# Rows between the experts and the last stage: stored in tile order without holes, their token numbers beside them

## The edit

`y_rows` gets 128 more rows and a column for the token number. ScalarE's queue stores each tile's 128 rows with one direct DMA at row 128 * u minus the holes of the tiles before it, so that the next tile overwrites the holes. That start is computed once on VectorE from a product that counts the holes. The last stage takes the rows in that order; SyncE reads the token numbers back with 24 small loads, and GpSimd stores the outputs with indirect DMAs by token number. The loads of the last stage's first 512 rows wait only for the stores of all tiles but the last two; their transposes stand between the halves of the last tile's down products, and the products without use there (WARM_ROWS) are gone. `wout_raw` is in two halves to make room. In stage A, the end of the block loop is taken apart: the first tile's up products in quarters between the last block's work, the rank products of group 3 earlier, the second gather earlier, 8 and 6 products without use ahead of the last block's transposes of the probabilities, and some small work of the gates later.

```diff
-    y_rows = nc.dram_tensor("y_rows", [N, D], F32).ap()
+    y_rows = nc.dram_tensor("y_rows", [N + P, D + 1], F32).ap()
...
# SyncE
-        sp.wait_ge(y_stored, tiles * 16)
+        sp.wait_ge(y_stored, last_tile(sp, 1) * 16)
         settle(sp)
...
         load_x2_pair(0, range(TG))
+        for j in range(2):
+            load_wout(j)
+        sp.dma_start(win_tail_raw[:, :, :], w_in.rearrange("(c p) f -> p c f", p=P)[:, :, WA:D2]).then_inc(win_tail_in, 16)
+        sp.wait_ge(y_done, tiles + 1)
+        settle(sp)
         for j in range(2, 4):
             load_wout(j)
+        sp.wait_ge(y_stored, tiles * 16)
+        settle(sp)
         load_x2_pair(1, range(2))
+        for n in range(N // P):
+            sp.dma_start(out_tok[:, n:n + 1], y_rows[n * P:(n + 1) * P, D:D + 1], allow_slow_non_contiguous=True).then_inc(tok_in, 16)
         with sp.Fori(0, NG - 2) as g:
             load_x2_pair(g + 1, range(2, TG))
             load_x2_pair(g + 2, range(2))
-            for t in range(TG):
-                store_out(g, t)
...
# GpSimd
-        def scatter(u):
...
-            pool.indirect_dma_start(y_rows, bass.IndirectOffsetOnAxis(sidx[:, 0:1], 0), y_sb[:, :], None,
-                                    bounds_check=N - 1, oob_is_err=False).then_inc(y_stored, 16)
...
             gather(u)
-            scatter(u - 3)
+            pool.wait_ge(y_out, u - 2)
             pool.wait_ge(gate_in, 16 * (u - 2))
             settle(pool)
             fetch_gates(u - 2)
...
         ahead = 4
-        split_wout(0)
-        scatter(last_u)
-        for f in range(1, ahead):
+        pool.wait_ge(y_done, tiles + 1)
+        settle(pool)
+        for f in range(ahead):
             split_wout(f)
...
+        pool.wait_ge(tok_in, 16 * (N // P))
+        for g in range(NG):
+            for t in range(TG):
+                pool.wait_ge(*row_out(g, t))
+                pool.indirect_dma_start(out, bass.IndirectOffsetOnAxis(out_tok[:, g * TG + t:g * TG + t + 1].bitcast(I32), 0), out_sb[:, t, :], None,
+                                        bounds_check=N - 1, oob_is_err=False).then_inc(out_stored[t], 16)
+            for t in range(TG):
+                pool.wait_ge(out_stored[t], 16 * (g + 1))
+            pool.sem_inc(out_free, 1)
...
# ScalarE
+        def store_y(u):
+            at = act.value_load(start_tab[0:1, bass.ds(u, 1)], min_val=0, max_val=N)
+            act.wait_ge(y_out, u + 1)
+            act.wait_ge(tok_out, u + 1)
+            settle(act)
+            act.dma_start(y_rows[bass.ds(at, P), :], y_sb[:, :]).then_inc(y_stored, 16)
+
         def tile_step(u):
             relu(u)
...
             hT_hi_evac(u)
+            if isinstance(u, int):
+                act.wait_ge(start_tab_done, 1)
+            store_y(u - 1)
...
         for t in range(TG):
             x2T_hi_evac(t, 0, t)
+        store_y(last_tile(act))
...
# VectorE
         link(V.tensor_reduce(toff[:, :], tri[:, :, :], AX.X, ALU.add))
+        xT_lo_evac(1)
         own_ranks(IN_A)
...
         V.tensor_tensor(slot_hot[:, lo:hi, :], *slots_of(lo, hi), ALU.is_equal).then_inc(last_hot_done, 1)
-        xT_lo_evac(1)
...
+            V.tensor_copy(y_sb[:, D:].bitcast(I32), idx[:, bass.ds(u, 1)]).then_inc(tok_out, 1)
             dve.wait_ge(gate_in, 16 * u + 16)
-            V.tensor_scalar(y_sb[:, :], ps[:, CY, :], gate_col[:, :], None, ALU.mult).then_inc(y_out, 1)
+            V.tensor_scalar(y_sb[:, 0:D], ps[:, CY, :], gate_col[:, :], None, ALU.mult).then_inc(y_out, 1)
...
# TensorE
+                if n == NB - 1:
+                    for _ in range(LAST_FILL[half]):
+                        mm(ps[:, PPT0 + half, HH * QB:], ident[:, :], ident[:, :], start=True, stop=True, skip_group_check=True)
...
+        rank_products(IN_A - 1)
+        x_tile(0)
+        pv(NB - 1)
+        gate_products(NB - 2)
+        first_up(0, 0)
+        x_transposes(NB - 1)
+        first_up(0, 1)
+        gate_products(NB - 1)
+        first_up(1, 0)
+        rank_products(IN_A)
+        first_up(1, 1)
...
         pe.wait_ge(unit_tab_done, 1)
-        pe.wait_ge(load_tab_done, 1)
-        tiles = filled_tiles(pe)
-        last_u = last_tile(pe)
-        weights_of_last = weights_at(last_u)
+        mm(ps[0:1, PL, 0:TCOLS], ones_col[:, :], empty[:, :], start=True, stop=True, skip_group_check=True).then_inc(holes_done, 1)
...
-        run_tiles(pe, 2, 0, tiles, tile_step)
-        for part in range(2):
-            expert_down(last_u, *weights_of_last, part)
-
-
-        pe.wait_ge(y_out, tiles)
-        settle(pe)
-        pe.wait_ge(win_split, 2 * DC * (WA // WPIECE))
-
-        def products_of_win(times):
...
-        products_of_win(WARM_ROWS[0])
-
+        with pe.Fori(2, FILLED) as u:
+            tile_step(u)
+        pe.wait_ge(load_tab_done, 1)
+        tiles = filled_tiles(pe)
+        last_u = last_tile(pe)
+        weights_of_last = weights_at(last_u)
+        run_tiles(pe, None, 0, tiles, tile_step)
...
-        for t in range(TG):
-            x2_tile(0, t)
-        products_of_win(WARM_ROWS[1])
+        for part in range(2):
+            for t in range(part * TG // 2, (part + 1) * TG // 2):
+                x2_tile(0, t)
+            expert_down(last_u, *weights_of_last, part)
+        pe.wait_ge(win_split, 2 * DC * (WA // WPIECE))
         for f in range(LAG):
+            if f == 1:
+                pe.wait_ge(y_out, tiles)
+                settle(pe)
             up(f, f, 0, 0)
```

More of the change, by code:

```diff
@@ L58 @@
 FILL = {-1: 12, 0: 6}
+LAST_FILL = (8, 6)
 QK_SLOTS, V_SLOTS, X_SLOTS = 4, 4, 4
@@ L75 @@
 RANK_AT = NB * E
+SCAN = 32
 QKW = HH * (QB + KEYS)
@@ L157, in attention_moe_rational @@
     split_tab = sb("split_tab", [1, TCOLS], I32)
+    start_tab = sb("start_tab", [1, TCOLS], I32)
+    out_tok = sb("out_tok", [P, N // P])
+    empty = sb("empty", [P, TCOLS])
+    ones_col = sb("ones_col", [P, 1])
+    first_row = sb("first_row", [1, TCOLS])
+    holes = sb("holes", [1, 2, SCAN + TCOLS])
     idx = sb("idx", [P, TCOLS], I32)
@@ L300, in attention_moe_rational @@
     hT_lo = sbc("hT_lo", [P, FC, P], F32R)
-    y_sb = sbc("y_sb", [P, D])
+    y_sb = sbc("y_sb", [P, D + 1])
     gidx = sbc("gidx", [P, 1], I32)
-    sidx = sbc("sidx", [P, 1], I32)
     tidx = sbc("tidx", [P, 1], I32)
@@ L311, in sbd @@
         return sb(name, shape, dt, st_d)
+    x2T_hi = sbd("x2T_hi", [P, 2, DC, G], F32R)
+    x2T_lo = sbd("x2T_lo", [P, 2, DC, G], F32R)
+    wout_raws, wout_los = [], []
+    with ExitStack() as st_raw:
+        wout_raws.append(sb("wout_raw_a", [P, FD // 2, D], F32, st_raw))
+    wout_los.append(sbd("wout_lo_a", [P, FD // 2, D], F32R))
+    x2_raw = sbd("x2_raw", [P, 2, D])
+    out_sb = sbd("out_sb", [P, TG, D])
+    with ExitStack() as st_raw:
+        win_tail_raw = sb("win_tail_raw", [P, DC, D2 - WA], F32, st_raw)
+    win_tail_lo = sbd("win_tail_lo", [P, DC, D2 - WA], F32R)
     wout_hi = sbd("wout_hi", [P, FD, D], F32R)
     with ExitStack() as st_raw:
[L316 to L319, removed]
+        wout_raws.append(sb("wout_raw_b", [P, FD // 2, D], F32, st_raw))
+    wout_los.append(sbd("wout_lo_b", [P, FD // 2, D], F32R))
     win_tail_hi = sbd("win_tail_hi", [P, DC, D2 - WA], F32R)
-    x2_raw = sbd("x2_raw", [P, 2, D])
-    x2T_hi = sbd("x2T_hi", [P, 2, DC, G], F32R)
-    x2T_lo = sbd("x2T_lo", [P, 2, DC, G], F32R)
     num = sbd("num", [P, SLOTS, G])
@@ L373, in attention_moe_rational @@
     wout_split = sem("wout_split")
+    tok_in, out_free = sem("tok_in"), sem("out_free")
     x2_in, x2_first = [sem("x2_in0"), sem("x2_in1")], [sem("x2_first0"), sem("x2_first1")]
+    start_tab_done, rows_ready, holes_done, tok_out = sem("start_tab_done"), sem("rows_ready"), sem("holes_done"), sem("tok_out")
     x2T_done, x2T_hi_out, x2T_lo_out = sem("x2T_done"), sem("x2T_hi_out"), sem("x2T_lo_out")
@@ L399, in x2T_bank @@
     def x2T_bank(n, t):
-        return DH_ + t % 2 if isinstance(n, int) and 2 <= n < TG else DT + t % 2
+        return CH + t % 2 if isinstance(n, int) and 2 <= n < TG else DT + t % 2
     def h_bank(n, f):
@@ L574, in load_wout @@
             fs = slice(j * quarter, (j + 1) * quarter)
-            sp.dma_start(wout_raw[:, fs, :], wout_v[:, fs, :]).then_inc(wout_in[j], 16)
+            sp.dma_start(wout_raws[j // 2][:, j % 2 * quarter:(j % 2 + 1) * quarter, :], wout_v[:, fs, :]).then_inc(wout_in[j], 16)
         sp.wait_ge(h_done, tiles * 2)
-        settle(sp)
-        for j in range(2):
-            load_wout(j)
-        sp.wait_ge(y_done, tiles + 1)
         settle(sp)
@@ L586, in load_x2 @@
             if isinstance(n, int) and 2 <= n < TG:
-                sp.dma_start(out_sb[:, n, :], y_rows[bass.ds(row, P), :]).then_inc(x2_first[s], 16)
+                sp.dma_start(out_sb[:, n, :], y_rows[bass.ds(row, P), 0:D]).then_inc(x2_first[s], 16)
                 return
@@ L591, in load_x2 @@
                 settle(sp)
-            sp.dma_start(x2_raw[:, s, :], y_rows[bass.ds(row, P), :]).then_inc(x2_in[s], 16)
```

(103 more changed lines are left out.)

30 lines of the change are left out of this document (removed).

## What the kernel has to compute

```python
# attention in chunks of 32, context 16 before and 8 after, 8 memory keys: q, k, v are [4, 8, 768, 64]
attn_out = _attn_ref(q, k, v, mem_k, mem_v)
x = attn_out.transpose(0, 2, 1, 3).reshape(3072, 512)

# each token goes to one of 8 experts (top 1)
logits = x @ w_gate + modality_bias[modality_id]
e_idx = np.argmax(logits, axis=1)
gate_w = softmax(logits)[np.arange(N), e_idx]
for e in range(8):
    mask = e_idx == e
    out[mask] = gate_w[mask, None] * (np.maximum(x[mask] @ w1[e], 0.0) @ w2[e])   # F = 1024
x = out

# last stage: 512 -> 2048, a rational function of each value, 2048 -> 512
h = x @ w_in
g = (a[0] + a[1] * h + a[2] * h**2 + a[3] * h**3) / (1.0 + abs(b[0]) * abs(h) + abs(b[1]) * h**2 + 1e-6)
return g @ w_out
```

## Baseline

| what | before |
|---|---|
| median of 3 runs (lowest, highest) | 1053.0 us (1047.48, 1054.44) |
| the profiled execution: its time, its span | 1052.89 us, 1051.0 us |
| mean granted clock of TensorE | 0.989 |
| TensorE busy | 1025.2 us (98%) |
| VectorE, ScalarE, GpSimd busy | 721.9, 587.9, 232.1 us |
| chain that ended last | PE 88%, DVE 6%, issue 3%, DMA 2% |
| expert tiles (L1581: 208 transposes, 8 a tile) | 26 |
| one turn of the expert loop (spacing of L1581 in the chain of waits) | 12.25 us |
| the turn's end before the last up products (L1594 to L1571) | 475.26 us |
| `out<-out_sb` by SyncE, issue to landing, x24 | 2.1 us |
| `y_rows<-y_sb,sidx` indirect by GpSimd, x26 | 2.8 us |

### Its profile

One profiled execution on the slowest core, in us unless ns is written; L12 is line 12 of the kernel. 1 busy time (PEld: TensorE's weight loads), 2 busy tenths in 40 slices (PEclk: granted clock), 3 DMA queues, 4 the chain that ended last, 5 costly groups with the idle time before them and its releaser, 6 DMA issues.

```text
span 1051.0 us, 19418 instructions
## 1 busy us (share of the span) xinstructions
PE 1025.2 (98%) x5785; PEld 859.6 (82%) x5786; DVE 721.9 (69%) x1174; ACT 587.9 (56%) x1111; POOL 232.1 (22%) x357
## 2 busy tenths in 40 slices
PE   8999998899999999999999999999999999999998
PEld 5999987688888888887778888888888888888886
DVE  5899975542222432233499989888888988988886
ACT  5888861332222422233477666676666667667664
POOL 4445584333332223323245200000000000000000
PEclk9999978999999999999999999999999999999999
DMA  7787850511103311243410010011001001000101
GB/s 237 263 249 235 285 185 26 174 67 50 40 32 124 117 40 39 70 163 104 161 41 1 1 60 20 0 42 37 0 0 70 10 0 60 0 0 0 41 1 41
DMA packets 36635, 81.08 MB, mean 77 GB/s; under 512 B 6286, under 2 KB 7022, under 8 KB 36592
## 3 DMA queue, kind: packets, MB, share of 16 engines
q1 hardware_dynamic: 30496, 64.26, 18.5%
q0 software_dynamic: 6096, 16.27, 4.7%
HBM read 62.41 MB, written 19.41 MB: 78 GB/s over the span
## 4 chain that ended last, share of the span: by engine, by line
PE 88%; DVE 6%; issue 3%; DMA 2%; ACT 1%; DVEq 0%; SPq 0%; POOL 0%; POOLq 0%; ACTq 0%
PE ps L1684 8%; PE ps L1686 8%; PE ps L1685 8%; PE ps L1672 8%; PE ps L1670 8%; PE ps L1671 8%; PE ps L1571 4%; PE ps L1573 4%; PE ps L1572 4%; PE ps L1594 4%; PE ps L1596 4%; PE ps L1595 4%; PE ps L1452 3%; PE ps L1581 2%; PE ps L1431 2%
## 5 line engine op out<-in xcount | busy, mean ns | idle before, releaser
L1684 PE MATMUL ps<-wout_hi,gT_hi 128*128 128x512 f32 x384 | 151.5, 394 | 2.1 <-DVE gT_lo L1354 2.1
L1686 PE MATMUL ps<-wout_hi,gT_lo 128*128 128x512 f32 x384 | 149.7, 390 | 0.0
L1685 PE MATMUL ps<-wout_lo,gT_hi 128*128 128x512 f32 x384 | 149.5, 389 | 0.0
L952 ACT ACTIVATE den<-ps 128x512 f32<-128x512 f32 x96 | 57.4, 598 | 158.7 <-PE ps L1672 158.7
L1670 PE MATMUL ps<-x2T_hi,win_hi 128*128 (+1 forms) x336 | 130.9, 390 | 0.9 <-DVE num L1333 0.9
L1672 PE MATMUL ps<-x2T_hi,win_lo 128*128 (+1 forms) x336 | 130.8, 389 | 0.0
L1671 PE MATMUL ps<-x2T_lo,win_hi 128*128 (+1 forms) x336 | 130.7, 389 | 0.0
L1327 DVE TENSOR_TENSOR num<-num,ps 128x512 f32<-128x512 f32 x96 | 65.8, 685 | 44.3 <-ACT num L953 44.1
L1123 DVE TENSOR_TENSOR xT_lo<-ps,xT_hi 128x512 fp32r<-128x512 f32 x27 | 18.7, 691 | 106.9 <-ACT xT_hi L866 106.9
L852 ACT ACTIVATE probs<-masked,negmax 96x128 f32<-96x128 f32 x256 | 80.4, 392 | 15.6 <-DVE negmax L1030 14.2
L1594 PE MATMUL ps<-w_hi,hT_hi 128*128 (+1 forms) x208 | 85.6, 412 | 1.6 <-DVE y_sb L1243 1.6
(11 more groups left out here) (220 smaller groups left out, 2242.7 us busy)
## 6 DMA issues: line engine op xcount, KB each, us to landing
w_raw<-moe_w SPq DMA_DIRECT2D x32, 512.0 KB, 5.8
qk_in<-qk SPq DMA_DIRECT2D x32, 448.0 KB, 5.2
v_in<-v SPq DMA_DIRECT2D x32, 260.0 KB, 4.1
x_rows<-x_sb SPq DMA_DIRECT2D x32, 192.0 KB, 2.4
out<-out_sb SPq DMA_DIRECT2D x24, 256.0 KB, 2.1
x_raw<-y_rows SPq DMA_DIRECT2D x22, 256.0 KB, 2.7
wout_raw<-moe_w_out SPq DMA_DIRECT2D x4, 1024.0 KB, 7.4
win_raw<-moe_w_in POOLq DMA_DIRECT2D x16, 224.0 KB, 4.8
```

What stands on the lines that cost most here:

```text
L1684: mm(bank, gT_hi[:, gs, tok], wout_hi[:, f, :], start=f == 0, stop=False, skip_group_check=True)
L1685: mm(bank, gT_hi[:, gs, tok], wout_lo[:, f, :], start=False, stop=False, skip_group_check=True)
L1686: last = mm(bank, gT_lo[:, gs, tok], wout_hi[:, f, :], start=False, stop=f == FD - 1, skip_group_check=True)
```

## A guess before measuring

TensorE was taken to bound the kernel, its expert loop being products back to back, so gains come only from gaps around the loop: 13.2 + 4 - 3 = 14 us off, giving 1039 us, range 1031 to 1048.

## Measured

Slower: a run takes 0.59% more time than it did.

| | before | after |
|---|---|---|
| median (lowest to highest), 12 runs each | 1050.66 us (1045.34 to 1055.4) | 1056.49 us (1055.12 to 1058.79) |
| the profiled execution: its time, its span | 1052.89 us, 1051.0 us | 1056.22 us, 1054.4 us |
| mean granted clock of TensorE | 0.989 | 0.993 |
| TensorE busy | 1025.2 us | 1019.6 us |
| a tile's turn in the middle of the expert loop | 12.25 us | 12.27 us |

The ratio of after to before is 1.0059, with a 95% interval of 1.0042 to 1.0076: the change costs 6 us, where 14 us less were forecast.

The account below looks back on a forecast made before the run.

Parts of the forecast that it names:

- The final store as an indirect one: At the program's end: the final store, now an indirect one issued by GpSimd, costs about 1 us more.
- The end of the loop: After the expert loop: rows load early, so the last stage starts near 497.6 instead of 510.84, minus 13.2 us.
- Ahead of the loop: Before the expert loop: two TensorE stretches ending on a wait, 3.52 and 3.21 us; about 4 of those 6.7 go.
- The reading of the load table behind the loop: Moved from ahead of the expert loop; with the second tile's earlier evacuation it should take off about 4 us.
- 24 loads of token numbers: In SyncE's queue ahead of the next rows: loads of single token numbers cost about 1 us.
- ScalarE's store in each turn: In the expert loop: ScalarE waits for rescaled rows, which may delay its relu where weights change, about 1 us together.
- the strongest way to the other side: In the expert loop: ScalarE's new wait makes each of 24 turns 0.7 us longer, 17 us, giving 1056 us.

## Afterwards

### Why the prediction was wrong

The forecast was 1039 us, 14 us less than before; measured were 1056.5 us, 6 more than the 1050.7 of the kernel before. The work around the expert loop did bring the last stage forward, by 15.5 us in the profiled executions. Two costs outweigh that, and the main cause of the measured slowdown is these two together: 10.8 us at the end of the program, 7.7 of them GpSimd's closing drain (a DRAIN instruction that stands at the end of the program on each of the five engines in all eight traces), and 8.1 us in the last stage, which 128 or 896 unused bytes a partition take away again. With the last 512 rows stored by SyncE and with 896 unused bytes, the changed kernel took 1036.6 us. That kernel shows what the two costs are worth and is no replacement: it leaves the last 512 output rows in tile order instead of token order. A kernel that stores all rows in token order and doesn't pay the drain was not built.

- **The final store as an indirect one: put at 1 us, measured 10.8. This is the step that failed first.** The forecast gave no working for its 1 us; from issue to landing the two kinds of store differed by 0.7 us before (2.8 and 2.1). It left out, first, that GpSimd issues the stores one behind the other, 1.28 us apart, so that the last begins at 1043.60, 3.3 us behind ScalarE's copy: this and the landing make 3 us. Second, and larger: in both kernels the engine that issues the last store is also the last to end its drain (SyncE at 1050.8 us before, GpSimd at 1054.2 after). GpSimd's closing drain took 7.67 us after its last store, and before it was hidden at 607 us, where it took 7.84 us. Letting GpSimd do nothing but wait for the end in the kernel before put the same 7.84 us behind the last store, and the kernel took 1058.9 us beside 1049.0. With the last 512 rows stored directly by SyncE, in tile order, the changed kernel took 1046.4 us: the drain ran at 970.9 us beside products, and from ScalarE's last copy to the end it took 3.2 us instead of 14.1. The drain starts at 1046.5, behind the wait for the last store that ends at 1046.4, and it took between 7.35 and 7.84 us in all eight kernels, at 607 us as at the end, so the 7.67 us are put down to the drain itself and not to a wait for the stores.
- **The last stage: taken as unchanged, measured 8.1 us longer.** The forecast had no term for memory addresses. The new tensors are declared ahead of those of the last stage, other than most of `w_in`, and so moved them; by how much is shown by no trace, and the 1152 bytes are the author's estimate. The up products started 232 ns apart instead of 227, without idle time and at a granted clock of 1.00. Adding 1152 unused bytes to the kernel before made its last stage 544.3 us instead of 536.2, and adding 128 or 896 unused bytes to the changed kernel brought 536.2 and 536.3 back (1049.0 and 1049.4 us in all, against 1056.5). The up products make some 6 of the 8.1 us, the down products the other 2 (an estimate from the mean steps between 620 and 1000 us, times the number of products). Why some products are slow and others not is open. A hint is that up products whose two operands moved together kept their pace: those with the last 256 columns of `w_in` kept 389 or 390 ns, and those of the expert loop kept 227 ns from start to start; those with one moved and one unmoved operand went from 389 to 394 to 397 ns. But it doesn't hold for the down products, whose operands all moved: in the last stage two of the three median steps in a set rose from 227 to 231 ns, and in the expert loop one rose from 227 to 233.
- **The end of the loop: put at 13.2 us less, measured 11.1, and 9.1 with the new gap in the loop.** The mechanism was right: the rows were there early, and from the first transposes to the last stage's first product it took 7.5 us (487.84 to 495.33), forecast 7.6. What was off is where those 7.5 us begin. They were put near 490 on the time axis of the kernel before, when the load was to land, and the products of the tile before the last near 487.5, one turn after 475.26. But 475.26 is not the end of a turn: it is where the chain of waits leaves TensorE, just behind the start of the h transposes at 475.05. One turn later, at 487.31, stand the last tile's h transposes, and behind them the second half of the down products of the tile before the last, up to 490.9. The last tile's down products start at 492.68, so TensorE stood for 1.6 us for the late gates, not for 5. In the changed kernel the first transposes start 5.0 us after the last tile's h transposes (482.88 to 487.84), 1.19 us of it without work. That is 492.3 on the old axis, 2.3 us later than put.
- **Ahead of the loop: put at 4 us less, measured 6.8 in this pair of executions, but for another reason.** The wait for the second tile's evacuation and the reading of the load table were to go. Their 6.7 us did shrink to 0.9, but waits for gathered rows (3.1 us), for h (2.0), for y (1.9) and for the token table (1.2) came instead, and idle time did not shrink (9.2 us against 7.8 from 160 to 200 us). The gain there goes with the clock: the granted clock from 120 to 160 us was 0.80 before and 1.00 after. In steps of 5 us from 125 to 150 us the granted clock before was 1.00, 0.55, 0.50, 0.59 and 1.00. Why it fell was not shown: TensorE stood for 0.32 us between 118 and 132 us. The granted clock differs from one execution to the next, though the work of the stretch is the same: the kernel before had 0.80, and its fourth tile's transposes started at 217.7 us; with 1152 unused bytes it had 0.86 and 214.8 us, and with only GpSimd's wait added at the end 0.96 and 211.5 us. So part of the 6.8 us is chance. Over these three traces with the old order ahead of the loop and the five with the new one (1.00 in all five), the transposes start at 214.8 and 210.8 us in the median, 4 us apart, which is the 4 us of the forecast by luck. With these 4 us in place of 6.8, the change adds up to 6.2 us more, near the 5.8 of the medians. Whether the new order keeps the clock up, and by what, was not tried.
- **The reading of the load table behind the loop: counted as gain, and it made a gap.** TensorE now reads the number of tiles when the first 24 tiles are through. There its next product starts at 461.84 where the one before started at 459.63, 2 us lost that did not exist before; ahead of the loop one of the stretches it was to relieve was 3.21 us. All five kernels with the new order have this gap, and the three with the old one don't; that the reading itself is the cause is argued from its place, as no run tried it alone.
- **24 loads of token numbers, 1 us: no cost.** TensorE's list of waits has no wait for rows of a later group in either kernel, and with 896 unused bytes the last stage with these loads took 536.3 us beside 536.2 in the kernel before, without them.
- **ScalarE's store in each turn, 1 us, and as the strongest way to the other side 0.7 us in each of 24 turns: no cost seen.** The turns are 12.267 us against 12.253, 0.3 us in all, and even that goes with the added bytes and not with the store: the kernel before with 1152 unused bytes, which has no such store, took 12.267 too, and the changed kernel with 128 or 896 unused bytes, which has it, took 12.253. The time named for that way, 1056 us, is near the measured one, but by another cause.

### What to carry to other kernels

Look at what each engine does behind its last useful instruction: GpSimd's closing drain, hidden at 607 us before, was paid in full (7.67 and 7.84 us) where GpSimd was made to finish last, so let the last stores be issued by an engine whose drain is short (7 ns on SyncE here, 7.7 us on GpSimd). Here that asks for more than another engine's name on the store, as direct stores left the rows in tile order. When a change adds small tensors in front of large matmul operands, compare the start-to-start time of the same products before and after, and where it grew, try a small unused tensor in front of the large ones; here 128 bytes a partition in a place where nothing uses them were worth some 7 us, and 896 as much. But measure it product by product: those of the expert loop moved as well and hardly lost (12.267 us a turn instead of 12.253). And when a lead at one place shrinks evenly later on, divide it by the number of instructions before looking for a wait (8.1 us over 2,304 products here, 3.5 ns each).

### What the runs showed of the hardware

- GpSimd's closing drain took 7.84 us at 607 us, 7.84 behind a bare wait at the end, 7.67 behind indirect stores, and 7.35 at 971 and 965 us: within 0.5 us of each other in all eight kernels. SyncE's took 7 ns, ScalarE's 0.63 us, VectorE's 0.73 us, and TensorE's, which was hidden in every kernel, 3.8 to 3.9 us.
- The up products of the last stage, 512 columns each, started 227 ns apart (median, 620 to 1000 us) in the kernel before, and in the changed one with 128 or 896 unused bytes a partition; they started 232 ns apart in the changed kernel without them, and in the kernel before with 1152 unused bytes. The granted clock was 1.00 in all of these.
